# Attention in front of two dense layers: x0 subtracted by a product with minus identity, new orders on four engines, four bank pairs in the first step

**Profiler page.** How to read it: one execution, slowest core, us unless ns; L and a number is a source line. 1 busy time by engine, 2 the same in 40 slices (tenths; PEclk the granted TensorE clock), 3 DMA queues, 4 the chain that set the end, 5 groups by cost and what they waited for, 6 DMA issues and landing times. The chain is left out here.

```text
span 1131.3 us, 22093 instructions
## 1 busy us (share of the span) xinstructions
PE 1020.5 (90%) x8596; PEld 787.1 (70%) x8597; DVE 523.8 (46%) x947; ACT 413.3 (37%) x778; POOL 295.4 (26%) x238
## 2 busy tenths in 40 slices
PE   3789999999998499999999999999934999999997
PEld 2578888888887478888888888888832555556554
DVE  4688888888885265423324233332343222222221
ACT  3466666666666254323323232232201111111111
POOL 4556666666664000000000000000011112221221
PEclk8799999999999799999999999999955999999999
DMA  5112222222211442010010100101065523310300
GB/s 135 29 45 72 72 72 72 72 72 72 58 45 30 111 141 70 15 65 7 28 56 14 56 14 28 56 14 42 0 221 197 179 88 137 136 45 28 136 19 7
DMA packets 65141, 77.98 MB, mean 69 GB/s; under 512 B 5434, under 2 KB 55922, under 8 KB 65072
## 3 DMA queue, kind: packets, MB, share of 16 engines
q1 hardware_dynamic: 62000, 70.24, 20.0%
q0 software_dynamic: 3072, 6.75, 1.8%
HBM read 60.78 MB, written 18.98 MB: 71 GB/s over the span
## 5 line engine op out<-in xcount | busy, mean ns | idle before, releaser
L851 DVE TENSOR_TENSOR g<-r 128x512 f32<-128x512 f32 x96 | 66.5, 693 | 253.9 <-ACT r L797 253.9
L797 ACT ACTIVATE r<-bank_d 128x512 f32<-128x512 f32 x96 | 57.4, 598 | 267.3 <-PE bank_d L895 267.3
L893 PE MATMUL bank_d<-xh,wi_l 128*128 128x512 f32 x288 | 116.5, 404 | 13.4 <-DVE wo_l L840 13.4
L1318 PE MATMUL bank_e<-w1s,xgT 128*128 x264 | 118.0, 605 | 2.7 <-issue 2.7
L1226 POOL MEMSET xg<- 128x786 f32 x1 | 0.8, 753 | 450.1 <-POOLq L696 450.1
L1334 PE MATMUL bank_e<-w2s,hT 128*128 x352 | 115.4, 487 | 0.0
L894 PE MATMUL bank_d<-xl,wi_h 128*128 128x512 f32 x288 | 114.6, 398 | 0.0
L893 PE MATMUL bank_d<-gh,wo_l 128*128 128x512 f32 x288 | 114.6, 398 | 0.0
L895 PE MATMUL bank_d<-xh,wi_h 128*128 128x512 f32 x288 | 114.6, 398 | 0.0
L895 PE MATMUL bank_d<-gh,wo_h 128*128 128x512 f32 x288 | 113.7, 395 | 0.0
L894 PE MATMUL bank_d<-gl,wo_h 128*128 128x512 f32 x288 | 113.5, 394 | 0.0
(11 more groups left out here) (171 smaller groups left out, 1760.7 us busy)
## 6 DMA issues: line engine op xcount, KB each, us to landing
w1s<-w SPq DMA_DIRECT2D x8, 1536.0 KB, 6.4
w2s<-w SPq DMA_DIRECT2D x8, 1536.0 KB, 10.9
x_rows<-row SPq DMA_DIRECT2D x24, 196.5 KB, 2.2
kraw<-keys SPq DMA_DIRECT2D x12, 384.0 KB, 3.6
kqT<-queries SPq DMA_DIRECT2D x24, 192.0 KB, 4.4
vraw<-values SPq DMA_DIRECT2D x12, 384.0 KB, 3.7
qT<-queries SPq DMA_DIRECT2D x24, 192.0 KB, 4.1
x_tiles<-yT SPq DMA_DIRECT2D x48, 96.0 KB, 3.4
```

Of the source, the lines that this page charges most:

```text
L797: nc.scalar.activation(r[:, f % 2], bank[:, f % 4, :], ACT.Relu).then_inc(r_done, 1)
L851: nc.vector.tensor_tensor(g[:, f % 2], r[:, f % 2], r[:, f % 2], ALU.mult).then_inc(g_done, 1)
L893: mm(dst, al, bh, start=first, stop=False)
L1318: last = mm(bank[:, 2 * u + half, :], xgT[:, u, k], w, start=k == 0, stop=k == KD - 1)
```

**Starting point.**

| | us |
|---|---|
| median of 3 runs | 1131.73 (1131.37 to 1131.87) |
| profiled run | 1133.05 |
| its span in the profile | 1131.3 |
| PE busy over the span | 1020.5 (90%) |
| DVE, ACT, POOL busy | 523.8, 413.3, 295.4 |

**Task.**

```python
k_n = k / (np.linalg.norm(k, axis=-1, keepdims=True) + 1e-06)
for t in range(S):
    kt, vt, bt = (k_n[:, :, t], v[:, :, t], beta[:, :, t, None])
    y[:, :, t] = np.einsum('bhd,bhde->bhe', q[:, :, t], state)
    v_old = np.einsum('bhde,bhd->bhe', state, kt)
    state = state + bt[:, :, :, None] * np.einsum('bhd,bhe->bhde', kt, vt - v_old)
```

**Modification.**

- `resid_x0` and its semaphore d1s_done go. `ax` starts each group with one matmul of x0 against a new constant, minus the identity (level LEVELS + 1 of ch), and adds the 16 products al, ah on it. `resid` stays as it was.
- The order of all four engines' loops is new, and TensorE's pass now begins with `merge_y(t, 2)`, `ax(t - 1)`.
- Step 0 alone uses other banks: `kT_bank` gives each of its four transposes a bank of its own, `gram_bank` gives each gram part a bank pair of its own, and the waits between the parts go.
- `state` on TensorE and VectorE, `state_keys` and `advance` are left out for the last two steps (`lives_on`), and `out_state` waits for x1 itself.
- 30 matmuls of 512 columns run on TensorE as soon as the constants are there (`WARM`). The constants' DMAs are issued by ScalarE inside the attention's block, and ScalarE's first function is a square root of a spare tile.

```diff
-        MG, LOW = G * MERGES, MERGES // 2
+        MG, LOW, WARM = G * MERGES, MERGES // 2, 30
 
         def live(s):
             return 0 <= s < NS
+
+        def lives_on(s):
+            return 0 <= s < NS - 2
+
+        def gram_bank(s, part, hh):
+            return 2 + hh if s else (2, 4, 0, 6)[part] + hh
+
+        def kT_bank(s, j):
+            return 2 + j % 2 if s else (0, 1, 6, 7)[j]
...
             for t in range(-1, NS + 2):
+                values(t - 1)
+                high_part(t, 0)
+                high_part(t, 1)
                 keys(t + 1)
-                values(t - 1)
                 low_part(t)
+                squares(t + 2)
                 state_keys(t)
-                high_part(t + 1, 0)
                 advance(t - 2)
-                squares(t + 2)
-                high_part(t + 1, 1)
...
+            nc.scalar.dma_start(cf[:], c32).then_inc(s_const, 16)
+            nc.scalar.dma_start(ch[:], c16).then_inc(s_const, 16)
             act.wait_ge(s_const, 32)
+            nc.scalar.activation(spare[:], cf[:, 0:G * H], ACT.Sqrt)
             for l in range(LOW, MERGES):
                 if l == MERGES - 1:
                     roots(0)
                 nc.scalar.activation(yh[:, l], wide(ch[:, 0, :], G * H), ACT.Copy).then_inc(high_set_up, 1)
+            kT_copy(0, 0)
             for t in range(-1, NS + 2):
-                pt_copy(t - 1, 6)
-                r0_half(t - 1)
-                kT_copy(t + 1, 0)
-                x0_copy(t - 1)
                 kT_copy(t + 1, 1)
                 p_copy(t, 1)
+                x0_copy(t - 1)
                 pt_copy(t, 1)
                 p_copy(t, 2)
                 pt_copy(t, 2)
                 p_copy(t, 3)
                 pt_copy(t, 3)
+                roots(t + 2)
+                p_copy(t, 4)
                 pt_copy(t, 4)
-                p_copy(t, 4)
-                roots(t + 2)
+                p_copy(t, 5)
+                pt_copy(t, 5)
+                base_copy(t + 1, 0)
                 o_copy(t - 1, 0)
-                p_copy(t, 5)
                 o_copy(t - 1, 1)
-                base_copy(t + 1, 0)
-                pt_copy(t, 5)
+                pt_copy(t, 6)
                 base_copy(t + 1, 1)
+                kT_copy(t + 2, 0)
+                r0_half(t)
...
-            def resid_x0(s):
-                if not live(s):
-                    return
-                for g in range(G):
-                    dve.wait_ge(x0_out, s * G + g + 1)
-                    nc.vector.scalar_tensor_tensor(heads(r0s, g, DM), heads(x0, g, DM), -RES, heads(r0s, g, DM), ALU.mult, ALU.add).then_inc(d1s_done, 1)
...
-                r0(t - 1)
                 merge(t, 1)
-                resid_x0(t - 1)
+                gram(t + 1, 0)
+                merge(t, 2)
                 resid(t - 1)
-                merge(t, 2)
-                gram(t + 1, 0)
                 merge(t, 3)
                 gram(t + 1, 1)
                 solved(t - 1)
+                norms(t + 2)
                 merge(t, 4)
                 gram(t + 1, 2)
                 base(t + 1, 0)
                 state(t - 1)
                 gram(t + 1, 3)
-                norms(t + 2)
                 merge(t, 5)
                 inverse_norms(t + 2)
                 base(t + 1, 1)
                 merge(t, 6)
+                r0(t)
...
+                if s == 0:
+                    pe.wait_ge(kT_out, (1, 2, 3, 4)[part])
+                elif part:
...
                     pe.wait_ge(x0_out, s * G + g + 1)
+                    mm(bank[:, 6 + g, 0:DM], ch[:, LEVELS + 1, :], heads(x0, g, DM), start=True, stop=False, skip_group_check=True)
                     for h in range(H):
                         for part in (al, ah):
                             last = mm(bank[:, 6 + g, D * h:D * h + D], part[:, s % 2, H * g + h, :], x0[:, DM * g + D * h:DM * g + D * h + D],
-                                      start=part is al, stop=part is not al)
+                                      start=False, stop=part is not al, skip_group_check=True)
...
-                pe.wait_ge(stn_out, s * G + g + 1)
+                pe.wait_ge(x1_out, s * G + g + 1)
+                if lives_on(s):
+                    pe.wait_ge(stn_out, s * G + g + 1)
...
+            for i in range(WARM):
+                mm(bank[:, 7, :], ch[:, 0, :], ch[:, 0:4, :], start=True, stop=True)
             pe.wait_ge(pool_set_up, 5)
             kT(0, 0)
             kT(0, 1)
-            for t in range(-1, NS + 2):
-                gram(t + 1, 0)
+            for part in range(4):
+                gram(0, part)
+            base(0, 0)
+            base(0, 1)
+            merge_y(0, 1)
+            kT(1, 0)
+            kT(1, 1)
+            merge_p(0, 1)
+            gram(1, 0)
+            for t in range(0, NS + 2):
+                merge_y(t, 2)
+                ax(t - 1)
                 merge_p(t, 2)
-                apply_inverse(t - 1, r1h, r1h_out, x1_ready)
                 merge_y(t, 3)
                 gram(t + 1, 1)
+                apply_inverse(t - 1, r1h, r1h_out, x1_ready)
                 merge_p(t, 3)
+                gram(t + 1, 2)
                 merge_y(t, 4)
-                gram(t + 1, 2)
                 state(t - 1)
                 merge_p(t, 4)
                 gram(t + 1, 3)
+                merge_y(t, 5)
                 out_state(t - 1, 0)
-                merge_y(t, 5)
                 out_state(t - 1, 1)
+                base(t + 1, 0)
+                merge_p(t, 5)
                 out(t - 1, 0)
-                merge_p(t, 5)
+                merge_y(t, 6)
                 out(t - 1, 1)
-                base(t + 1, 0)
-                merge_y(t, 6)
                 base(t + 1, 1)
+                merge_p(t, 6)
                 ks(t)
-                merge_p(t, 6)
                 kT(t + 2, 0)
                 merge_y(t + 1, 1)
+                kT(t + 2, 1)
                 apply_inverse(t, r0h, r0h_out, x0_ready)
-                kT(t + 2, 1)
                 merge_p(t + 1, 1)
-                ax(t)
-                merge_y(t + 1, 2)
+                gram(t + 2, 0)
...
+    levels.append(-eye)
```

More of the change, by code:

```diff
@@ L20, with attention @@
 RES = 4096.0
-def attention(nc, kh, vh, qt, bt, cf, ch, xT, s_const):
+def attention(nc, kh, vh, qt, bt, c32, c16, cf, ch, xT, s_const):
     f32, f16 = mybir.dt.float32, mybir.dt.float16
@@ L46, in attention @@
         kst = sb("kst", [128, 2, G * PAIRS, 2, HALF])
+        spare = sb("spare_a", [128, G * H])
         bv = sb("bv", [128, G * DM])
@@ L197, in state_keys @@
             def state_keys(s):
-                if not live(s):
+                if not lives_on(s):
                     return
@@ L272, in kT_copy @@
                     nc.scalar.activation(kqT[:, s % 2, 2 * j:2 * j + 2, 0:2, :],
-                                         bank[:, 2 + j % 2, :].rearrange("p (a k t) -> p a k t", a=2, k=2), ACT.Copy).then_inc(kT_out, 1)
+                                         bank[:, kT_bank(s, j), :].rearrange("p (a k t) -> p a k t", a=2, k=2), ACT.Copy).then_inc(kT_out, 1)
             def base_copy(s, g):
@@ L393, in gram @@
                     nc.vector.tensor_tensor(aq[:, 0:2 + w:1 + w, h0:h0 + 3:2, :].rearrange("p k a t -> p a k t"),
-                                            bank[:, 2 + hh, :].rearrange("p (a k t) -> p a k t", a=2, k=2),
+                                            bank[:, gram_bank(s, part, hh), :].rearrange("p (a k t) -> p a k t", a=2, k=2),
                                             cf[:, 256:512].rearrange("p (k t) -> p k t", k=2).unsqueeze(1).broadcast_to([128, 2, 2, 128]),
@@ L497, in kT @@
                 for j in range(2 * half, 2 * half + 2):
-                    if j >= 2:
+                    if s >= 1 and j >= 2:
                         pe.wait_ge(kT_out, s * 4 + j - 1)
@@ L503, in kT @@
                         for k, src in enumerate((kn, kb)):
-                            last = nc.tensor.transpose(bank[:, 2 + j % 2, (2 * a + k) * 128:(2 * a + k + 1) * 128],
+                            last = nc.tensor.transpose(bank[:, kT_bank(s, j), (2 * a + k) * 128:(2 * a + k + 1) * 128],
                                                        src[:, 2 * j + a].rearrange("p h d -> p (h d)"), ident)
@@ L520, in gram @@
                         rows = slice(HALF * hh, HALF * hh + HALF)
-                        last = mm(bank[:, 2 + hh, 256 * a:256 * a + 256], kqT[rows, u, pair, 0, :], kqT[rows, u, pair, 1:3, :], start=True, stop=True)
+                        last = mm(bank[:, gram_bank(s, part, hh), 256 * a:256 * a + 256], kqT[rows, u, pair, 0, :], kqT[rows, u, pair, 1:3, :], start=True, stop=True)
                         if a:
@@ L1366, in program @@
         cf = ctx.enter_context(nc.sbuf_tensor("cf", [128, 608], f32))
-        ch = ctx.enter_context(nc.sbuf_tensor("ch", [128, LEVELS + 1, 128], f16))
+        ch = ctx.enter_context(nc.sbuf_tensor("ch", [128, LEVELS + 2, 128], f16))
```

(7 more changed lines are left out.)

9 lines of the change are left out of this document (4 added, 5 removed).

**Outcome.** Faster: a run takes 2.2% less time than it did.

The changed kernel takes 1107.27 us (median of 4 runs, 1102.86 to 1108.52), the kernel before 1131.8: ratio 0.9778, 95% interval 0.976 to 0.9795. That is 24.5 us saved where 31.5 were forecast. The profiled run took 1108.52 with a span of 1106.7, against 1131.3.

A forecast was written before the change was run, and what follows sets the result against it. TensorE's in-order queue, held up by late VectorE results, was taken as the bound. Savings of 9 + 0 + 13.8 + 2.2 + 6.5 = 31.5 us, subtracted from 1131.73, gave 1100.2 us, range 1087 to 1115.

The forecast's parts named there:

- the likeliest case: The forecast for the whole kernel: 1100.2 us, its own range 1092 to 1108, chance 0.58.
- The bound and the main wait: In attention, TensorE's queue waits 1.37 us for VectorE's level-2 product; 2.2 of VectorE's 3.22 us are behind GpSimd's low part.
- The steady step: Nine equal middle steps of attention: from 28.13 to 26.6 us each, 13.8 us saved, bounds 25.4 and 28.13.
- The two identity products' price: Two matmuls added to TensorE's queue in each steady step: 0.16 us each, 0.33 a step.
- The waits: TensorE's remaining waits in a steady step: 0.9 + 0.15 + 0.1 + 0.1 + 0.25 = 1.5 us.
- The start: Attention ahead of step 0: 9 us saved, bounds 5 and 11; last gram eviction at 23.4 to 25 us.
- Step 0: First attention step, with no earlier step to fill it: 25.3 against 25.40 us, nothing saved, bounds -2 and +3.
- a falling clock: Sign that the forecast fails: the clock falls in the middle of attention; no size given.
- Step 10: Last but one attention step: some 24.2 against 26.43 us, 2.2 saved, bounds 0 and 3.
- Step 11 and tail: Last attention step and its end: 6.5 us saved, bounds 4 and 9, with 3.5 and 1.8 for left-out state updates.
- A new wait takes the place of the old: Rival: ScalarE's copies or the transposes keep the steady step at 28.13 us; kernel at 1114, chance 0.21.
- All waits covered: Rival: VectorE is never late and the steady step goes to 25.4 us; kernel at 1089, chance 0.14.

The follow-up runs named there:

- experiment 1: Changed kernel with the x0 subtraction back on VectorE and the identity product taken out: 1121.84 us, ratio to before 0.9911.
- experiment 2: Kernel before with the identity product in place of VectorE's x0 subtraction, all orders as before: 1115.98 us, ratio 0.985.
- experiment 3: Kernel before with VectorE's subtraction reading x0 from the PSUM bank instead of its SBUF copy: 1122.18 us, ratio 0.9911.
- experiment 4: Changed kernel with step 0 on the one bank pair and the waits of before: 1110.86 us, ratio 0.981.
- experiment 5: Changed kernel with 21 idle matmuls of 512 columns in the waits of step 0: 1102.28 us, ratio 0.9728.
- experiment 6: Changed kernel without the 30 warm-up matmuls: 1105.92 us, ratio 0.9786.
- experiment 11: Changed kernel with experiment 5, experiment 8 and experiment 9 together: 1097.44 us, ratio to before 0.9697.
- experiment 10: Changed kernel with inverse_norms ahead of the last gram's eviction on VectorE: 1118.22 us, ratio 0.9886.
- experiment 7: Changed kernel with the state updates kept for the last two steps: 1107.87 us, ratio 0.9788.
- experiment 8: Changed kernel with the level-2 product ahead of the first gram's eviction on VectorE: 1099.27 us, ratio 0.9716.
- experiment 9: Changed kernel with the second and third steps' key loads behind a wait, the third's also behind the first queries: 1107.45 us, ratio 0.9797.

**Why the prediction was right, and where not.**

**Direction and range** held: 1107.27 lies in 1087 to 1115 and in the likeliest case's own range, 1092 to 1108. The size did not: 24.5 us instead of 31.5.

**The bound and the main wait.** TensorE's queue with VectorE late for the level-2 product: shown by experiments 1 to 3. The cause named for VectorE's 3.22 us, a wait behind GpSimd, is shown by experiment 3; only half of that wait is for the low part that the prediction named.

The Trainium skill (SBUF — State Buffer, section Who interferes with whom) says that a VectorE instruction with two SBUF inputs contends with a GpSimd one that reads SBUF, and one with at most one SBUF input, outside the two-port modes, does not. By that, experiment 3 agrees on both sides: 3.22 us with two, 1.01 with one. It also lists `tensor_scalar` among the instructions that can take both ports, and line 384 is one: 1.36 us beside the high part, 0.16 without.

**The steady step.** The terms were right and the choice was wrong. The sum of the prediction was 25.1 + 0.33 + 1.5 = 26.9; measured 26.90. I then took 26.6, part of the way to a table that had no gaps between kinds of matmuls, and these 0.3 us are 2.7 of the 7 us missing. The two identity products' price: between the start of line 615 and the first product behind it are 0.16 us, as taken. The waits: 0.47 and 0.31 us for the level-2 product where 0.5 and 0.4 were laid out, and 0.36 a step ahead of line 606 (3.5 us in 260) where 0.25 was. Line 384 grew to 1.36 us as forecast from the earlier trace rows and had cover nearly to the end: TensorE waits 0.3 for level 6, where 0.1 was said. What the text left unsaid, and experiments 1 and 2 show: the whole gain of the step is the subtraction's. The new orders are worth 0.06 us beside the identity product and cost 0.4 without it, with the subtraction where experiment 1 has it.

**The start:** 7.05 instead of 9, within its bounds. The last eviction came at 24.56, in the window given (23.4 to 25), so it is 6.5 us earlier than before. The 9 needs its early end, 23.4 (7.7 us), and GpSimd's keys at once behind the high part, as the prediction has it. They waited 0.82 us for the norms, because line 388 stood for 2.05 us behind the high part. Before, the same wait was 1.31 us, behind line 370:

```profile
29.07 1.79 POOL L194 TENSOR_TENSOR kn<-kraw,nrm 128x768 f32<-128x768 f32 x1 [0.82 <-DVE nrm L394]
```

```profile
33.50 1.31 DVE L370 TENSOR_SCALAR nrm<-nrm 128x16 f32<-128x16 f32 x1 [0.28 <-ACT nrm L263]
...
36.09 1.79 POOL L184 TENSOR_TENSOR kn<-kraw,nrm 128x768 f32<-128x768 f32 x1 [1.31 <-DVE nrm L380]
```

So the 2 us missing are 1.2 of the eviction and 0.8 of this wait. In the steady step I had charged it; in the start I let the keys run free of it, though the trace of before has it at the same place. The first transpose at 15.98 lies outside of what was given (14.8 to 15.1), and so do the 15.32 to 15.65 of the other kernels' traces with the new start. The warm-up was over in time (15.5 against the keys' 15.98). What the constants' new place and ScalarE's square root are worth was not tried apart.

**Step 0:** the step of the prediction that failed. I wrote that it closes at 25.3 against 25.40, bounds -2 and +3; it took 29.09, outside the bounds. Of the 3.7 us, 2.5 are the clock (experiments 4 to 6: 26.57, 26.58 and 26.56 us wherever it stays at 1.00) and 1.2 the order. Of these 1.2, the gram ahead of the level-2 product costs 0.5 (experiment 11 against 5, 26.11 and 26.58 us). Which part of the order costs the rest is open. That it is the norms' place behind the high part is not shown: moving them ahead made step 0 longer (experiment 10). I had named a falling clock as what would break the forecast only for the middle, where TensorE is never idle for long. Its danger was in the stage without filler.

**Step 10:** 2.15 against 2.2. **Step 11 and tail:** 8.48 against 6.5, inside the bounds. The updates' own share was overrated (3.5 us in experiment 7, where the last one ran at the high clock; 5.3 said). The rest, 5 us, I put down to the chain of step 11 and to the clock, without an experiment that parts them. Before, the last update and the two last outputs ran from 375.03 to 383.62, up to 381.0 at a clock of 0.50; the outputs run at 1.00 after:

```profile
354.60 2.05 PE L641 MATMUL bank_a<-qT,st 128*128 128x128 f32 x16
356.58 1.95 PE L650 MATMUL bank_a<-aq,x 128*48 128x128 f32 x32
```

**The rivals.** "A new wait takes the place of the old" would have been a step of 28.13; it is what experiment 10 makes of the kernel by moving one block of VectorE's order. "All waits covered" (25.4) was not reached; one swap goes a third of the way there from 26.90 (experiment 8, 26.40).

**What to carry to other kernels.**

A VectorE operation whose duration varies from one place to the next with the same shape is likely to be waiting, not working: look at what GpSimd runs beside it, and move one operand to PSUM or the work to TensorE before rewriting any order. In a pipeline of in-order queues lay out the stages without filler (first and last) apart from the steady one, and price their idle time on TensorE at the low clock too: a microsecond gained ahead of such a stage can come back as one lost in it. When a sum of measured terms and a neater table disagree, take the sum.

**What the runs showed of the hardware.**

- Idle work shortened real work: 21 matmuls that nobody reads took step 0 from 29.09 to 26.58 us, because the clock stayed at its high level (2.4 GHz) instead of falling to 1.2 within it.

The Trainium skill (TensorE: Matmul & The Clock Gate, section What's actually happening) says that the low clock is the default and that activity releases it. By that, experiment 5 agrees, and so do the transposes of the start, 0.27 to 0.30 us each behind the warm-up and 0.42 to 0.45 without it (experiment 6). Step 0 of experiment 6 goes the other way: less activity ahead of it, and the clock stayed at 1.00.

- Whether the clock fell in step 0 depended on what was ahead of it and not only on step 0's own idle time: the kernel without warm-up and that with one bank pair have the same step 0 unfilled, TensorE busy 19.79 us of 26.6, and kept 1.00. The six kernels with the warm-up, four bank pairs and nothing in the waits (the changed kernel, experiments 1 and 7 to 10) all had a low stretch in step 0: a mean clock of 0.88 and 28.58 to 29.58 us. What ahead of step 0 decides it is not shown.
- Loads asked for at the same time from two queues landed later than in a row. The constants were asked for at 0.75 and 1.2 us in all kernels. They were there at 4.30 to 4.42 us in the three traces where the keys' loads follow from 2.03 us on, and at 5.73 to 6.39 in the ten where the first of these goes out at 0.75 from another queue. Holding back the other two of the keys' loads did not bring them outside of that spread (5.79).
